# Moving a subtraction to VectorE and a key copy to ScalarE in the first stage of an attention and expert kernel

## The edit

VectorE no longer copies key windows, except the first two of a batch. After the maxima of a tile it waits for its own result and adds the negated maxima to all 480 columns with one broadcast instruction, from PSUM to SBUF. ScalarE copies and scales the key window of tile s+2, and takes one exponential of 480 columns in place in SBUF. The next scores into the same PSUM bank wait for the subtraction where they waited for the exponential.

```diff
@@ scalar
             def local_exp(b, t):
-                act.wait_ge(row_max_made, b * NT + (t + 1))
-                if t >= 2:
-                    act.wait_ge(probsT_done, b * NT + (t - 1))
-                for p in range(PAIRS):
-                    last = nc.scalar.activation(probs[:, t % 2, KEYS * p:KEYS * p + KEYS],
-                                                bank(t % 2, KEYS * p, KEYS * p + KEYS), ACT.Exp,
-                                                bias=neg_row_max[:, t % 2, p:p + 1])
-                last.then_inc(probs_ready, 1)
+                act.wait_ge(scores_shifted, b * NT + (t + 1))
+                both = probs[:, t % 2, 0:PAIRS * KEYS]
+                nc.scalar.activation(both, both, ACT.Exp).then_inc(probs_ready, 1)
+
+            def key_window(b, t):
+
+                act.wait_ge(scores_done, b * NT + (t - 1))
+                nc.scalar.activation(k_win[:, t % 2, :, 0:WK], kT[:, :, QT * t:QT * t + WK], copy, scale=SCALE
+                                     ).then_inc(kwin_ready, 1)
...
                         local_evacuate(b, step - 2)
+                    if step + 2 < NT:
+                        key_window(b, step + 2)
                     if step < NT:
                         local_exp(b, step)
@@ vector
             def key_window(b, t):
 
-                if t >= 2:
-                    dve.wait_ge(scores_done, b * NT + (t - 1))
-                nc.vector.tensor_scalar_mul(k_win[:, t % 2, :, 0:WK], kT[:, :, QT * t:QT * t + WK], SCALE
-                                            ).then_inc(kwin_ready, 1)
+                nc.vector.tensor_scalar_mul(k_win[:, t, :, 0:WK], kT[:, :, QT * t:QT * t + WK], SCALE
+                                            ).then_inc(kwin_first, 1)
 
             def local_max(b, t):
                 dve.wait_ge(scores_done, b * NT + (t + 1))
                 nc.vector.tensor_reduce(neg_row_max[:, t % 2, :],
                                         bank(t % 2, 0, PAIRS * KEYS).rearrange("p (c k) -> p c k", c=PAIRS),
                                         AX.X, ALU.max, negate=True).then_inc(row_max_made, 1)
+                dve.wait_ge(row_max_made, b * NT + (t + 1))
+                if t >= 2:
+                    dve.wait_ge(probsT_done, b * NT + (t - 1))
+                nc.vector.tensor_tensor(probs[:, t % 2, 0:PAIRS * KEYS].rearrange("p (c k) -> p c k", c=PAIRS),
+                                        bank(t % 2, 0, PAIRS * KEYS).rearrange("p (c k) -> p c k", c=PAIRS),
+                                        neg_row_max[:, t % 2, :].unsqueeze(2).to_broadcast([P, PAIRS, KEYS]), ALU.add
+                                        ).then_inc(scores_shifted, 1)
...
                         local_sums(b, step - 4)
-                    if step + 2 < NT:
-                        key_window(b, step + 2)
                     if 0 <= step - 4 < NT:
                         local_norm(b, step - 4)
@@ tensor
-                pe.wait_ge(kwin_ready, b * NT + (t + 1))
+                if t < 2:
+                    pe.wait_ge(kwin_first, b * 2 + (t + 1))
+                else:
+                    pe.wait_ge(kwin_ready, b * (NT - 2) + (t - 1))
                 if t >= 2:
-                    pe.wait_ge(probs_ready, b * NT + (t - 1))
+                    pe.wait_ge(scores_shifted, b * NT + (t - 1))
...
-                    pe.wait_ge(probs_ready, b * NT + NT - 1 + i)
+                    pe.wait_ge(scores_shifted, b * NT + NT - 1 + i)
```

More of the change, by code:

```diff
@@ L207, in build @@
             "vwin_ones vexp_ones weights_split opening q_opened")
[L209 to L212, removed]
+        local_done, key_max_made, summary_keys, sums_made, sums_done, summary_values, kwin_first, kwin_ready = names(
+            "local_done key_max_made summary_keys sums_made sums_done summary_values kwin_first kwin_ready")
+        scores_done, row_max_made, scores_shifted, probs_ready, probsT_done, probsT_ready = names(
+            "scores_done row_max_made scores_shifted probs_ready probsT_done probsT_ready")
         local_pv_done, den_made, rden_made, x_ready, xT_done, x_hi_made, x_lo_made = names(
```

## What the kernel has to compute

```python
k_sum = k.reshape(B, H, nb, block, D).max(axis=3)      # B, H, S, D = 2, 8, 768, 64; block 32
v_sum = v.reshape(B, H, nb, block, D).mean(axis=3)
scores_l = scale * q @ k.T                             # banded: |i - j| < 16
scores_s = scale * q @ k_sum.T + np.log(block)
scores_all = np.concatenate([masked scores_l, scores_s], axis=-1)
scores_all = scores_all - np.max(scores_all, axis=-1, keepdims=True)
a = np.exp(scores_all)
a = a / (np.sum(a, axis=-1, keepdims=True) + 1e-09)
out = a @ np.concatenate([v, v_sum], axis=2)
```

## Baseline

| | |
|---|---|
| time, median of 3 runs | 529.51 us (528.93 to 530.18) |
| the profiled execution's span | 528.2 us |
| busy: PE, DVE, ACT, POOL | 502.7 (95%), 229.7 (43%), 206.8 (39%), 48.8 (9%) us |
| chain that ended last | PE 92%, DVE 3%, DMA 1%, issue 1%, ACT 1% |
| first stage, batch 1 (16 to 62 us): row maxima L583, x12 | 651 ns each |
| the same: key windows L578, x10 | 767 ns each |
| the same: one exponential of 120 columns L385, x48 | 365 ns each |
| score matmuls L814 of two steps in a row, tiles 9 and 10 | begin at 39.31 and 41.82 us |

### Its profile

How to read it: one execution, slowest core, us unless ns; L and a number is a source line. 1 busy time by engine, 2 the same in 40 slices (tenths; PEclk the granted TensorE clock), 3 DMA queues, 4 the chain that set the end, 5 groups by cost and what they waited for, 6 DMA issues and landing times.

```text
span 528.2 us, 10690 instructions
## 1 busy us (share of the span) xinstructions
PE 502.7 (95%) x3900; PEld 437.1 (83%) x3900; DVE 229.7 (43%) x526; ACT 206.8 (39%) x462; POOL 48.8 (9%) x62
## 2 busy tenths in 40 slices
PE   0899999999999999999979999999999999999995
PEld 0789988879888888888868898887888888888884
DVE  6886464652523232232275736555353223232320
ACT  0575237661422222222258713666342222222222
POOL 5785100000000000000310000000000000000004
PEclk9999999999999999999999999999999999999998
DMA  8796000100112212127555400001002212121103
GB/s 226 205 229 174 1 1 2 41 2 1 40 48 73 78 41 79 40 79 211 130 173 125 140 17 0 3 3 40 2 3 78 78 42 79 40 79 55 64 2 119
DMA packets 25197, 37.56 MB, mean 71 GB/s; under 512 B 14529, under 2 KB 15041, under 8 KB 25153
## 3 DMA queue, kind: packets, MB, share of 16 engines
q1 hardware_dynamic: 22656, 31.15, 21.2%
q0 software_dynamic: 864, 3.22, 2.0%
q10 hardware_dynamic: 1632, 2.62, 1.3%
HBM read 33.83 MB, written 3.15 MB: 70 GB/s over the span
## 4 chain that ended last, share of the span: by engine, by line
PE 92%; DVE 3%; DMA 1%; issue 1%; ACT 1%; SPq 0%; POOL 0%; POOLq 0%; PEldq 0%
PE ps L857 25%; PE ps L858 23%; PE ps L859 23%; PE ps L922 5%; PE ps L814 3%; PE ps L909 3%; PE ps L841 3%; PE ps L851 2%; PE ps L827 1%; DMA kT<-in_k_cols 1%; PE ps L938 1%; DVE k_win L578 1%; PE ps L930 1%; PE ps L817 1%; DVE probs L571 1%
## 5 line engine op out<-in xcount | busy, mean ns | idle before, releaser
L857 PE MATMUL ps<-q_hi,ff_hi 128*128 128x512 f32 (+1 forms) x256 | 86.4, 338 | 0.2
L858 PE MATMUL ps<-q_lo,ff_hi 128*128 128x512 f32 (+1 forms) x256 | 86.4, 337 | 0.0
L858 PE MATMUL ps<-h_lo,ff_hi 128*128 128x256 f32 (+1 forms) x256 | 86.4, 337 | 0.0
L857 PE MATMUL ps<-h_hi,ff_hi 128*128 128x256 f32 (+1 forms) x256 | 86.2, 337 | 0.0
L859 PE MATMUL ps<-q_hi,ff_lo 128*128 128x512 f32 (+1 forms) x256 | 86.0, 336 | 0.0
L859 PE MATMUL ps<-h_hi,ff_lo 128*128 128x256 f32 (+1 forms) x256 | 86.0, 336 | 0.0
L716 DVE SCALAR_TENSOR_TENSOR h_lo<-ps,h_hi 128x512 fp32r<-128x512 f32 x64 | 35.7, 558 | 79.3 <-ACT h_hi L466 79.3
L466 ACT ACTIVATE h_hi<-ps 128x512 fp32r<-128x512 f32 x64 | 31.4, 491 | 92.6 <-PE ps L859 92.6
L857 PEld LDWEIGHTS ps<-q_hi,ff_hi 128*128 128x128 f32 x256 | 48.6, 190 | 5.9 <-issue 0.5
L857 PEld LDWEIGHTS ps<-h_hi,ff_hi 128*128 128x128 f32 x256 | 48.6, 190 | 5.3
L859 PEld LDWEIGHTS ps<-q_hi,ff_lo 128*128 128x128 f32 x256 | 48.5, 189 | 5.3
(11 more groups left out here) (132 smaller groups left out, 867.2 us busy)
## 6 DMA issues: line engine op xcount, KB each, us to landing
stage<-in_w_ff SPq DMA_DIRECT2D x32, 512.0 KB, 3.7
v_win<-in_v_rows SPq DMA_DIRECT2D x24, 195.0 KB, 3.2
kT<-in_k_cols SPq DMA_DIRECT2D x8, 400.0 KB, 5.7
q_bd<-in_q_tiles SPq DMA_DIRECT2D x48, 64.0 KB, 4.0
value_buf<-in_v_cols SPq DMA_DIRECT2D x8, 384.0 KB, 7.0
out_t<-out_sb ACTq DMA_DIRECT2D x4, 512.0 KB, 2.8
stage<-in_w_in POOLq DMA_DIRECT2D x4, 386.0 KB, 4.8
stage<-in_w_out POOLq DMA_DIRECT2D x2, 256.0 KB, 4.8
```

Source lines behind the costliest of these rows:

```text
L857: mm(out, w_hi, x_hi, start=start, stop=False, skip_group_check=True)
L858: mm(out, w_hi, x_lo, start=False, stop=False, skip_group_check=True)
```

## Expected

TensorE was taken as the bound in mid stage at 2.51 us a step, so only the stage's ends could move the time: 1.4 + 0.15 + 0.6 = 2.15 us at most, taken as 1.9, giving 531.4 us, range 529.9 to 532.8.

## On the chip

Run time went up by 0.54%.

The changed kernel takes 533.17 us (median of 13 executions, 530.46 to 535.14), the kernel before 529.78 us (13, 528.93 to 531.85) on the same chip. The ratio is 1.0054, 95% interval 1.0039 to 1.0069: slower by 0.5%. The ratio is taken over all executions and stands for 2.9 us; the medians are 3.4 us apart. The profiled execution of the changed kernel took 533.76 us, its span is 532.1 us. In a later comparison on another occasion the ratio was 1.0076 (1.0049 to 1.0103).

A forecast was written before the change was run, and what follows sets the result against it.

The forecast's parts named there:

- The price of the subtraction: On VectorE, each tile: 480 PSUM columns cost 0.65 us like the row maxima, plus 0.04 us for the wait.
- The start of batch 2: VectorE's chain there: 0.42 us more in each of three steps plus lost overlap, so batch 2 starts 1.4 us later.
- The start of batch 1: ScalarE's copies avoid key windows slow beside GpSimd (1.63 us instead of 0.35), paying back most; 0.15 us of loss remain.
- The end of the stage: TensorE's short step 12 waits about 0.3 us for VectorE's later output, 0.6 in both batches, some perhaps hidden.
- The middle: Mid stage: VectorE's step grows to about 2.4 us, still under TensorE's 2.51; ScalarE about the same; no gain.
- The rival for faster: Batch 1's slow key windows all on the path: 2.7 us shed against 1.4 lost, 528.2 us; chance of faster 0.12.

## Review

### Why the prediction was right, and what it did not see

The forecast was 531.4 us, 529.9 to 532.8, slower: 1.9 us over the 529.51 us known then. Measured were 533.17 us against 529.78, ratio 1.0054 (1.0039 to 1.0069). By the ratio the loss is 2.9 us, which on 529.51 gives 532.4 us, inside the range; by the medians it is 3.4 us. So the direction and the mechanism were right, and the size was short. **The main cause** is that the subtraction, 0.66 us on VectorE in the place of a key window that cost the path 0.27 us, lengthens the chain of row maxima and value sums on which TensorE waits at the start of each batch; at the end of the stage it delays a normalised output in the same way. Undoing the subtraction for the first three tiles left 1.0012 of the kernel before (530.28 us), for the last tile 1.0018 (530.30), and for both 0.9988 (528.92). And the kernel before, with VectorE delayed by one unused 0.64 us reduction in each of the first three steps, loses by itself: 532.07 us, 1.0047.

- *The price of the subtraction*, 0.65 us from the maxima over the same 480 columns: 0.66 measured. For 256 columns the same kind takes 0.42 us. The Trainium skill, page "VectorE: DVE Perf Modes", section on the TRN2 errata, gives (N + 151) / 0.96 ns for an fp32 tensor_tensor of N elements, an estimate of 657 ns for 480; the trace agrees with 658.
- *The start of batch 2*, forecast 1.4 us, of which 0.42 us a step for three steps and some lost overlap: from one value sum to the next it is 0.43 us more, and with the clock at 1.00 the transposes of the sums come 7.89 us after the first scores, 6.61 before, so 1.28. The extra for lost overlap was not needed, and nothing behind the sums gave the time back.
- *The start of batch 1*, forecast 0.15 us net: 0.39 us later at the sums, 0.30 given back behind them since the slow key window of step 4 is gone from VectorE, net 0.09. ScalarE's copy takes 0.52 us in both batches, where VectorE's took up to 1.78 beside GpSimd's weight splitting and 0.35 without it. The Trainium skill, "SBUF — State Buffer", section "Who interferes with whom", says that VectorE and GpSimd take one port pair by an exclusive lock and that tensor_scalar can use it; the trace fits, but no run here took GpSimd away.
- *The end of the stage*, forecast 0.3 us in each batch, perhaps partly hidden: TensorE idles 0.42 us in each, the values come 0.49 us later, and nothing is hidden.
- *The middle*, forecast unchanged at 2.51 us a step: so it was, and so it stayed with eight of the twelve tiles subtracted and both ends undone, which ran at 0.9988 of the kernel before.

These terms add up to 2.2 us with the waits of 0.42, and 2.35 with 0.49. Among executions whose mean granted clock was 0.997 or more the changed kernel has a median of 531.6 us (four) and the kernel before 529.4 us (57): 2.2 us. That is the part that was forecast, and the sum was right in its terms. How well the two agree is partly luck: there are only four such executions (530.46 to 531.79 us), and TensorE's pause at the turn of the batch loop, 0.26 and 0.69 us longer in two traces of the changed kernel, is in none of the terms.

- *Not in the forecast: the clock.* The changed kernel's median lies 1.6 us over those executions, the kernel before's 0.4 us over its own, so some 1.2 us of the 3.4 goes with the clock. Sixteen of the changed kernel's twenty executions had a mean clock under 0.997 (median 533.5 us), against 34 of 91 of the kernel before. In one trace TensorE waited 1.62 us for the value sums in both batches, had little to do for another microsecond, and was granted 0.50 of its clock for the next 6 us in batch 1; the stretch took 10.1 us instead of 7.2, 2.9 us lost each time. In the other trace the clock was 0.50 right behind the turn of the loop and stayed at 1.00 behind waits of 1.19 and 1.62 us for the sums; that cost 1.1 us. The Trainium skill, "TensorE: Matmul & The Clock Gate", section "What's actually happening", has it that the default is the lower clock and that activity releases it; the trace agrees in that the clock was 0.50, 1.2 of 2.4 GHz, behind the pauses and 1.00 in all of the dense middle.
- *What makes the clock fall* is not settled. Two runs speak for the waits at the sums as a cause: with unused matmuls put into them six of nine executions had 0.997 or more (532.38 us), and the kernel with the delayed VectorE fell under 0.997 in ten of twelve. Against it, or at least against it as the only cause: with the key windows alone moved, and no subtraction, eight of twelve fell under 0.997, with the half clock behind the turn of the loop; with both ends undone it was seven of twelve, and the same unused matmuls changed nothing there. So it is not shown what makes the clock fall in a given execution, nor that the change causes all of the 1.2 us.
- *The rival for faster*, that three slow key windows of batch 1 lay on the path and would give 528.2 us, failed. Moving only the early windows to ScalarE took 529.33 us: 0.72 us was gained before the first values in batch 1, and 0.34 lost in batch 2, where the exponentials wait behind the copy.

What stays open is the turn of the batch loop. TensorE's pause there was 1.98 us in the kernel before, 2.67 and 2.24 in two traces of the changed one, and 1.61 to 2.61 in the others, with no relation to what VectorE does that these traces show. The Trainium skill, "Runtime: NRT & Kernel Launch", section "Instruction fetch mechanics", says that a taken branch out of the fetched pages stalls for a fetch; the profile only calls it "issue". It can be why undoing the last tile alone gained 1.9 us by the ratios (1.0054 to 1.0018) and not the 0.8 of its two waits: its pause was 1.61 us. No run isolated it.

### What to carry to other kernels

Fewer and cheaper instructions on one engine gain nothing while another engine is the bound; cost a move where the stage fills and drains, and follow the chain of the engine that receives the work. Where TensorE is made to wait a microsecond or two longer at a place of little work, allow for the clock as well as for the wait: the cost showed only as a wider spread of times, and in the granted clock of each execution. An engine with the same work in another order may hand the wait on: the sums ahead of the subtraction made TensorE wait for ScalarE instead.

### What the runs showed of the hardware that was not expected

- In one execution a wait of 1.62 us and sparse work were followed by a granted clock of 0.50; it cost 2.9 us until it rose again, more than the wait. In two other traces the same wait was not. In three kernels, one of them without any subtraction, the clock stood at 0.50 right behind the turn of the loop.
- The granted clock of the rows does not tell all: in batch 1 the first scores took 2.06 us, as long as at 0.50, and the rows say 1.00 there, in the kernel before and in the changed one.
- An fp32 copy of 128x384 with a scale takes 0.35 us on VectorE alone, up to 1.78 us beside GpSimd's work (1.84 in one other kernel), and 0.52 us on ScalarE in either case.
- TensorE's pause at the turn of the batch loop differs by 1 us (1.61 to 2.67) between kernels whose TensorE instructions are nearly the same.
